# First and second keys loaded over 128 partitions, last heads' grams in banks of their own, first solution scaled in pieces on GpSimd

### What does this kernel compute?

```python
def _attn_ref(q, k, v, beta):            # batch 4, heads 8, 768 steps, head size 48
    k_n = k / (np.linalg.norm(k, axis=-1, keepdims=True) + 1e-06)
    for t in range(S):
        kt, vt, bt = (k_n[:, :, t], v[:, :, t], beta[:, :, t, None])
        y[:, :, t] = np.einsum('bhd,bhde->bhe', q[:, :, t], state)
        v_old = np.einsum('bhde,bhd->bhe', state, kt)
        state = state + bt[:, :, :, None] * np.einsum('bhd,bhe->bhde', kt, vt - v_old)
...
h = (x @ w1) * (x @ w2) @ w3;  x = h @ w_out          # 3072 tokens, 384 -> 1024 -> 384
...
# soft mixture of 8 experts with 4 slots each: softmax over tokens into the slots,
# two expert products with a relu between, softmax over slots back to the tokens
```

### What does the change do?

The first keys (stretch 0) go as eight transfers over all 128 partitions (rows 48 to 63 of each half are filled with bytes that nobody reads), the keys of stretch 1 as two such transfers in place of eight over 48 partitions. The second half of stretch 0's values is issued behind w1 and w2. The first grams of heads 6 and 7 go to pK and pY, so that VectorE takes heads 0 to 5 of the four tiles in four operations and the last two heads of all tiles in one. The first solution is no longer scaled whole: R is multiplied on GpSimd by the norm and by the scale, TM's tiles 1 to 3 are scaled there after the transpose, the diagonal of ones is set on GpSimd early. The three matmuls on Macc wait for three points of the solve. ScalarE's first conversion of w1 stands between its second and third copy of stretch 1's grams.

```diff
+AWAKE_AT = (11, 5, 0)
+EARLY = H - 2
...
+        def kq_wide(n, p, x, f0, f1):
+            src = bass.AP(kq.tensor, kq[n, 0, 0, x * (KQ_W // 2) + f0:].offset, [[D * KQ_W, 2], [KQ_W, 64], [1, f1 - f0]])
+            return KQ[p][:, x].rearrange("p h c t -> p (h c t)")[:, f0:f1], src
...
             for i in range(H // 2):
-                sp.dma_start(*kq_piece(0, 0, i, 0)).then_inc(kq_first[i], 16)
+                sp.dma_start(*kq_wide(0, 0, 0, 512 * i, 512 * i + 512)).then_inc(kq_first[i], 16)
...
             load_w3t(1)
-            reload_kq(1, 1)
-            load_kv(0, 0)
+            for x in range(2):
+                sp.dma_start(*kq_wide(1, 1, x, 0, KQ_W // 2)).then_inc(kq_in[1][x], 16)
+            kv_pieces(0, 0, (0,))
             sp.dma_start(w_raw[0], w1.rearrange("(c p) f -> p c f", p=128)).then_inc(w12_in[0], 16)
             sp.dma_start(w_raw[1], w2.rearrange("(c p) f -> p c f", p=128)).then_inc(w12_in[1], 16)
+            kv_pieces(0, 0, (1,))
...
                 if is_first(n):
-                    pool.wait_ge(x_link, 2)
+                    pool.wait_ge(prep_link, X_LINK)
+                    nc.gpsimd.memset(X.rearrange("p i j -> p (i j)")[:, 0:C * C:C + 1], 1.0).then_inc(diag_one, 1)
+                    pool.wait_ge(nrm_done, 1)
+                    pool.wait_ge(kv_in[0][0], landed(0, 0))
+                    rows0 = R[:, 0].rearrange("p (h d) -> p h d", h=H)
+                    nc.gpsimd.tensor_tensor(rows0, KV[0][:, 1, 0], nrm[0][:, 0].unsqueeze(2).broadcast_to([128, H, D]),
+                                            ALU.mult).then_inc(r_part, 1)
+                    pool.wait_ge(r_part, 1)
+                    pool.wait_ge(beta_turned, 1)
+                    nc.gpsimd.tensor_tensor(rows0, rows0, turned_scale[:, 0].unsqueeze(2).broadcast_to([128, H, D]),
+                                            ALU.mult).then_inc(r_done, 1)
+                    pool.wait_ge(tm_done, 1)
+                    late = TM[0][:, H:]
+                    by = turned_scale[:, 1:].rearrange("p s h -> p (s h)").unsqueeze(2).broadcast_to([128, 3 * H, C])
+                    nc.gpsimd.tensor_tensor(late, late, by, ALU.mult).then_inc(tm_scaled, 1)
                     values(1, STEPS)
                     return
...
             for i in range(STEPS):
                 gram_out(1, i, first_gram[1][i])
                 pt_copy(1, i)
-            w_high(0)
+                if i == 1:
+                    w_high(0)
...
             for i in range(STEPS):
-                first_keys(i, first_gram[0][i])
+                first_keys(i)
+            last_keys()
+            dve.wait_ge(gs_part, STEPS)
             set_up(0, 0, 0)
             set_up_root(0)
             set_up_rest(0, 0, 0)
+            nc.vector.transpose(turned_scale[:].rearrange("p a b -> p (a b)"), sys_s[:, 4]).then_inc(beta_turned, 1)
             solve_first()
-            r_rows(0, 0, 0, 0)
-            scale(0)
             turn_back(0, 0)
...
                 for pair in range(2):
-                    gram_products(0, pair, first_gram[0][2 * pair:2 * pair + 2], 2 * i, 2 * i + 2)
+                    if 2 * i < EARLY:
+                        last = gram_products(0, pair, first_gram[0][2 * pair:2 * pair + 2], 2 * i, 2 * i + 2)
+                    else:
+                        last = gram_products(0, pair, [pK, pY], 2 * i, 2 * i + 2,
+                                             lambda s, h: 256 * (s % 2) + 64 * (h - EARLY))
...
-            for sem_, i in ((r_done, 1), (x_link, 1), (x_link, 2)):
-                pe.wait_ge(sem_, i)
+            for left in AWAKE_AT:
+                pe.wait_ge(prep_link, X_LINK + 2 * (C - 2) - left)
                 mm(pK[:], ident[:], Macc[:, 0:HF], start=True, stop=True)
```

More of the change, by code:

```diff
@@ L42, with landed @@
 KM_COPIES = 3
+AWAKE_AT = (11, 5, 0)
+EARLY = H - 2
 Y_BESIDE = (2, 5, 7, 9, 10, 11, 14, 17, 19, 21)
 SPREAD = {1: (2, 6, 4, 6, 4, 7, 2, 5), 2: (5, 4, 4, 5, 4, 4, 4, 6), 3: (5, 2, 8, 4, 4, 4, 4, 5), 4: (3, 4, 5, 6, 4, 7, 2, 5)}
-def landed(k):
-    return 80 * (k + 1)
+def landed(k, half):
+    return (16, 64)[half] * (k + 1)
 def x_left(t):
@@ L60, in keys_landed @@
 def keys_landed(p, k):
-    return 64 * (k + p)
+    return 64 * k + 16 * p
 def pool_base(n):
@@ L173, in delta_moe_kernel @@
         sys_s = sb("sys_s", [128, 6, C])
+        turned_scale = sb("turned_scale", [128, STEPS, H])
         nrm = [sb(f"nrm{i}", [128, STEPS, H]) for i in range(2)]
@@ L234, in delta_moe_kernel @@
         kq_first = [sem(f"kq_first{i}") for i in range(H // 2)]
-        kv_in = [sem("kv_in0"), sem("kv_in1")]
+        kv_in = [[sem(f"kv_in{p}{half}") for half in range(2)] for p in range(2)]
         beta_in, phi_in, wot_in = sem("beta_in"), sem("phi_in"), sem("wot_in")
@@ L249, in delta_moe_kernel @@
         x_link = sem("x_link")
+        first_done, gs_part, pt_part, diag_one, beta_turned, r_part, tm_scaled = (sem(x) for x in ("first_done", "gs_part", "pt_part", "diag_one", "beta_turned", "r_part", "tm_scaled"))
         a_ps = sem("a_ps")
@@ L297, in kq_piece, with late_grams @@
                     kq[n, r].rearrange("d (x q f) -> d q x f", x=2, q=H // 2)[:, q])
+        def late_grams(c0):
+            return pKY.rearrange("p k (s h c) -> p (k s) h c", s=2, h=4)[:, :, 0:H - EARLY, c0:c0 + C]
         def up_bank(t, half, w):
@@ L345, in _, with kv_pieces @@
         def _(sp):
-            def kv_pieces(n, p):
+            def kv_pieces(n, p, halves=(0, 1)):
                 src = kv[n].rearrange("p (a s f) -> p a s f", a=2, s=STEPS)
@@ L350, in kv_pieces @@
                 half = STEPS // 2
[L351 to L356, removed]
+                if 0 in halves:
+                    sp.dma_start(dst[:, :, 0:half], src[:, :, 0:half]).then_inc(kv_in[p][0], 16)
+                if 1 in halves:
+                    for b in range(B):
+                        sp.dma_start(dst[quad(quarter(half, b)), :, half:],
+                                     src[quad(b), :, half:]).then_inc(kv_in[p][1], 16)
             def load_w3t(i):
@@ L373, in _ @@
             load_w3t(1)
-            reload_kq(1, 1)
-            load_kv(0, 0)
+            for x in range(2):
+                sp.dma_start(*kq_wide(1, 1, x, 0, KQ_W // 2)).then_inc(kq_in[1][x], 16)
+            kv_pieces(0, 0, (0,))
             sp.dma_start(w_raw[0], w1.rearrange("(c p) f -> p c f", p=128)).then_inc(w12_in[0], 16)
             sp.dma_start(w_raw[1], w2.rearrange("(c p) f -> p c f", p=128)).then_inc(w12_in[1], 16)
+            kv_pieces(0, 0, (1,))
             sp.wait_ge(part_ps, 2)
-            load_kv(1, 1)
+            kv_pieces(1, 1)
             def reload(n, p):
@@ L473, in values @@
                     pool.wait_ge(nrm_done, n + 1)
-                    pool.wait_ge(kv_in[p], landed(k))
+                    for half in range(2):
+                        if s1 > 2 * half:
+                            pool.wait_ge(kv_in[p][half], landed(k, half))
                     v = KV[p][:, 1, s0:s1].rearrange("p a b d -> p (a b) d")
@@ L499, in prep @@
                 if n == 1:
-                    pool.wait_ge(x_link, 2 * n + 2)
+                    pool.wait_ge(x_link, 2 * n)
                 values(1, STEPS)
@@ L515, in gram_out @@
             def gram_out(n, i, bank):
-                act.wait_ge(gram_done, n * STEPS + 2 * (i // 2 + 1))
+                act.wait_ge(gram_done, (n - 1) * STEPS + 2 * (i // 2 + 1))
                 s = GRAM_ORDER[i]
@@ L544, in key_merge @@
                 elif s == 0:
-                    act.wait_ge(kq_in[n % 2][r], keys_landed(n % 2, n // 2))
+                    for x in range(2):
+                        act.wait_ge(kq_in[n % 2][x], keys_landed(n % 2, n // 2))
                 if g > 1:
@@ L589, in _ @@
             for i in range(H // 2):
-                act.dma_start(*kq_piece(0, 0, i, 1)).then_inc(kq_first[i], 16)
+                act.dma_start(*kq_wide(0, 0, 1, 512 * i, 512 * i + 512)).then_inc(kq_first[i], 16)
             for b in range(B):
@@ L602, in _ @@
             for i in range(STEPS):
-                act.wait_ge(gs_done, i + 1)
-                pt_copy(0, i)
+                act.wait_ge(gs_part, i + 1)
+                nc.scalar.activation(PT[0][:, GRAM_ORDER[i], 0:EARLY],
+                                     first_gram[0][i][:].rearrange("p (h i) -> p h i", h=H)[:, 0:EARLY, C:2 * C],
+                                     ACT.Copy).then_inc(pt_part, 1)
+            act.wait_ge(gs_done, STEPS)
+            act.wait_ge(pt_part, STEPS)
+            nc.scalar.activation(PT[0][:, :, EARLY:],
+                                 late_grams(C),
+                                 ACT.Copy).then_inc(pt_raw, STEPS)
             def w_high(i):
@@ L731, in r_rows @@
             def r_rows(g, p, s, n):
[L732 to L739, removed]
                 dve.wait_ge(ks_done, g)
@@ L766, in mask_pt, with first_keys, last_keys @@
                                         ALU.mult).then_inc(pt_mask, 1)
```

(58 more changed lines are left out.)

### Where does the old version spend its time?

How to read it: one execution, slowest core, us unless ns; L and a number is a source line. 1 busy time by engine, 2 the same in 40 slices (tenths; PEclk the granted TensorE clock), 3 DMA queues, 4 the chain that set the end, 5 groups by cost and what they waited for, 6 DMA issues and landing times.

```text
span 487.6 us, 21398 instructions
## 1 busy us (share of the span) xinstructions
PE 446.4 (92%) x9729; PEld 322.8 (66%) x9729; DVE 236.8 (49%) x499; ACT 226.6 (46%) x408; POOL 183.8 (38%) x329
## 2 busy tenths in 40 slices
PE   4554899999999999999999999999999999999982
PEld 3323458777877878788677877777877778754442
DVE  3899677454643547344384316554353422244123
ACT  1222656454646455555364565555554564224112
POOL 1001399821388502887018881158830000000000
PEclk9975899999999999999999999999999999999997
DMA  8999503330005400065000541000094046599949
GB/s 190 386 248 305 142 3 82 79 107 5 3 15 119 132 6 3 3 132 132 4 3 4 122 118 27 4 5 3 9 387 171 3 175 196 195 416 426 423 175 372
DMA packets 21002, 64.96 MB, mean 133 GB/s; under 512 B 2352, under 2 KB 3760, under 8 KB 20016
## 3 DMA queue, kind: packets, MB, share of 16 engines
q1 hardware_dynamic: 20208, 62.71, 39.7%
q10 hardware_dynamic: 704, 0.89, 0.8%
HBM read 58.87 MB, written 4.72 MB: 130 GB/s over the span
## 4 chain that ended last, share of the span: by engine, by line
PE 83%; DMA 6%; SPq 5%; issue 2%; DVE 2%; ACT 1%; DVEq 0%
PE pB L1215 20%; PE pA L1215 20%; PE pKY L1117 5%; PE pD L1151 4%; PE pKY L1132 4%; PE pKY L1166 4%; DMA step_slab<-e_dram 3%; PE pT L1247 3%; PE pG L1247 3%; DMA arena<-kq_dram 3%; PE pD L1255 3%; SPq L366 2%; PE pT L1101 2%; PE pT L1178 2%; SPq L359 1%
## 5 line engine op out<-in xcount | busy, mean ns | idle before, releaser
L757 DVE TENSOR_TENSOR arena<-a_sb,pB 128x512 f32<-128x512 f32 x41 | 28.2, 688 | 137.6 <-PE pB L1215 134.7
L497 POOL TENSOR_TENSOR prod_p<-prep_slab 128x30 f32<-128x30 f32 (+9 forms) x150 | 75.4, 503 | 47.1 <-DVE prep_slab L826 36.1
L498 POOL TENSOR_TENSOR prep_slab<-prep_slab,prod_p 128x30 f32<-128x30 f32 (+9 forms) x150 | 81.9, 546 | 11.8
L1215 PE MATMUL pB<-whi,xhi 128*128 128x512 f32 x135 | 55.6, 412 | 0.0
L1215 PE MATMUL pB<-whi,xlo 128*128 128x512 f32 x135 | 53.3, 395 | 0.0
L1215 PE MATMUL pB<-wlo,xhi 128*128 128x512 f32 x135 | 53.1, 394 | 0.0
L1215 PE MATMUL pA<-whi,xhi 128*128 128x512 f32 x135 | 50.5, 428 | 0.0
L536 ACT ACTIVATE step_slab<-pKY 32x384 f32<-32x384 f32 x88 | 42.3, 481 | 14.9 <-PE pKY L1166 13.1
L1215 PE MATMUL pA<-wlo,xhi 128*128 128x512 f32 x135 | 46.6, 398 | 0.0
L1215 PE MATMUL pA<-whi,xlo 128*128 128x512 f32 x135 | 46.6, 397 | 0.0
L564 ACT ACTIVATE a_sb<-pA 128x512 f32<-128x512 f32 x47 | 28.1, 598 | 19.9 <-PE pA L1215 19.1
(11 more groups left out here) (287 smaller groups left out, 879.0 us busy)
## 6 DMA issues: line engine op xcount, KB each, us to landing
arena<-e_dram SPq DMA_DIRECT2D x7, 1536.0 KB, 14.3
arena<-kq_dram SPq DMA_DIRECT2D x44, 192.0 KB, 5.5
late_w<-e_dram SPq DMA_DIRECT2D x4, 1536.0 KB, 10.8
arena<-kv_dram SPq DMA_DIRECT2D x6, 768.0 KB, 5.3
arena<-kv_dram SPq DMA_DIRECT2D x24, 192.0 KB, 5.7
arena<-w3t_dram SPq DMA_DIRECT2D x2, 2048.0 KB, 20.6
arena<-w_dram SPq DMA_DIRECT2D x1, 4096.0 KB, 14.1
out_dram<-late_w SPq DMA_DIRECT2D x6, 576.0 KB, 5.5
```

Source lines behind the costliest of these rows:

```text
L497: link(nc.gpsimd.tensor_tensor(pv, a, x, ALU.mult))
L498: link(nc.gpsimd.tensor_tensor(dst, dst, pv, ALU.add))
L757: nc.vector.tensor_tensor(ab_tile(s, p)[:, half * HF:(half + 1) * HF], a_sb[:], up_bank(t, half, 1), ALU.mult).then_inc(ab_done, 1)
L1215: last = mm(up_bank(t, half, w), lhs[:, c * 128:(c + 1) * 128], rhs[:, w, c, fc], start=(k == 0), stop=(k == 3 * KC - 1))
```

### How fast was the old version?

| what | before |
|---|---|
| time, median of 3 | 490.02 us (488.53 to 490.61) |
| the profiled execution: its time, its span | 489.3 us, 487.6 us |
| TensorE busy share of the span, mean granted clock | 92%, 0.973 |
| first grams start, one for each of the four pieces of keys | 5.33, 8.38, 10.45, 12.32 us |
| loads, GB/s: 0 to 10 us, 10 to 20, 20 to 30, 30 to 40, 40 to 47 | 171, 361, 319, 217, 338 |
| w1 and w2: issued, issue to landing | 27.0 and 28.4 us, 20.9 and 24.2 us |
| granted clock: 30 to 40 us, 40 to 47, 47 to 60, 60 to 75 | 0.72, 0.50, 0.83, 1.00 |
| first solution: VectorE's last of the 30 pairs ends | 44.3 us |
| first TM ends, TensorE's first solve_rows starts | 48.4 us, 52.0 us |
| stretch 1: GpSimd's first pair starts, its last ends | 57.1 us, 99.0 us |
| stretch 1: TM ends, VectorE's rows behind it end, solve_rows starts | 105.3 us, 106.1 us, 107.7 us |

### What was predicted before the run?

VectorE's chain from first grams to TM was taken to bound the kernel ahead of the main loop. TM 5.5 us earlier plus some 3 from idle-time matmuls made 8.5, capped at about 7.5: 482.5 us, between 479.5 and 487.

### Did it help?

The edit cost 15.0% of the run time.

The kernel after takes 562.51 us (median of 4 runs, 561.76 to 563.42) against 489.88 us of the kernel before (median of 4). The ratio is 1.150, with a 95% interval of 1.147 to 1.153: 72.6 us slower. Its profiled execution has a span of 560.5 us, 72.9 us more than before, at a mean granted clock of 0.953.

A forecast was written before the change was run, and what follows sets the result against it.

The forecast's parts named there:

- The first keys 2 us earlier: Ahead of the main loop: key loads over 128 partitions instead of 48 come faster, an estimated 2 us.
- Fewer operations behind the last grams, 1.3 us less: On VectorE's chain, four operations after the last grams become one of about 0.6 us: 1.3 us less.
- R, scaling and diagonal off the chain, 2.0 us: Behind the first solve, these operations (44.40 to 46.38 us) leave VectorE's chain: 2.0 us less.
- TM's transpose 0.8 us shorter without GpSimd beside it: At the end of the first solution: 2.03 us beside GpSimd's values, 1.25 without them, so 0.8 us less.
- GpSimd's two operations on R cost the solve 0.5 us: During the first solve: GpSimd's operations on R run beside it and may cost it 0.5 us.
- TM 5.5 us earlier: Ahead of solve_rows: the terms on VectorE's chain together bring TM 5.5 us earlier.
- a small transpose that came in: On VectorE's chain to TM: a small added transpose costs 0.2 us.
- TensorE's idle-time matmuls give back 3 us: Ahead of solve_rows: with new waits and earlier keys, the three end about when TM does, giving some 3 us.
- 8.5 us in all, capped to 7.5 by GpSimd: Whole kernel: 8.5 us gained, capped at about 7.5 because GpSimd's solve of stretch 1 moves only 5.5 to 6.
- its strongest way to the other side: First tiles: instruction-fetch stop or 0.5 clock, and w1's conversion delaying Z, eat the gain: 491 us; slower overall had 0.06.
- Idle-time matmuls that no longer warm TensorE: At the first tiles: part of the way to 491 us, TensorE running them at the 0.5 clock; no separate chance.

### Why was the prediction wrong?

**The main cause.** The prediction said 482.5 us and the kernel takes 562.5, because the new key loads were slow: they moved 51 to 54 GB/s. The step that failed is the price of these loads, forecast as a gain: "the keys come faster: loads over 128 partitions moved over 390 GB/s at their best, those over 48 about 210 [...] I estimate 2 us". Loads like those of w1 and w2 also fill 128 partitions, but their source begins with 128 rows. What counted here is not how many partitions are written but how the source's pattern starts. The wide key load names its source as 2 blocks of 64 rows, and in the changed kernel such loads, when alone, kept only 0.13 to 0.14 of the sixteen DMA engines busy. They cost nearly the whole loss: put alone into the kernel before, they took it from 488.5 to 559.2 us; with the key loads alone put back over 48 partitions the changed kernel took 493.1 us; with the same bytes to the same partitions as two transfers of 64 rows 496.3 us, and as one transfer of 128 even rows (the host pads the keys) 489.5 us.

The Trainium skill has a rule for this in "DMA: Bandwidth & Descriptors", section "Why a DMA increments its semaphore by 16 and not by 1": the number of engines is the largest up to 16 that divides the slowest dimension (other than 1) of both sides. By that rule 2 and 128 give two engines, and 0.125 of sixteen; the trace agrees with 0.13. It gives eight for a source of 8 times 16 rows, where the trace has a share near half, and sixteen for 64 as for 128. The fourth piece of the keys could be used at 47.5 us with 2, at 20.3 with 8, at 13.1 with 64 and at 11.3 with 128; the last two differ also in the number of transfers, eight against four on each queue.

**How 35 us became 73.** The grams are the products of keys with keys and queries; TM is the first solution, turned back, with which TensorE's solve_rows starts the main loop. The first keys were late by 35 us, and TM by 32 (80.7 against 48.4). The rest came from the order of the queue, which the prediction left out: SyncE's issues stood behind the slow loads (phi's issue took 10.0 us in place of 0.6), and the second keys, 2 MB at some 51 GB/s, are an estimated 41 us of transfer. They were ready at 110.5 us, before at 36.7. Ahead of solve_rows TensorE still had their grams and the three idle-time matmuls to do, so solve_rows started at 120.2 us and the first products with w1 at 124.8, 68.7 us later than before. The other 4.2 us show at GpSimd's solve of the second stretch: ScalarE now converts w1 between the second and third copy of those grams, so its wait for w1 held the third copy back to 120.2 us; the solve started at 131.7 us, 74.6 us later than before, and VectorE waited 2.3 us for its end. With the wide loads alone in the kernel before the third copy ran at 116.0 us, ahead of w1, the solve started at 127.3, and the span was 558.6 us and not 560.5. So at most 1.9 of the 4.2 us hang on this link; the rest is open.

**The first keys 2 us earlier: even with loads that work 1.0.** With the loads as 128 even rows the fourth piece's grams start at 11.3 us, before at 12.3.

**Fewer operations behind the last grams, 1.3 us less: right in kind, 0.8 measured.** With the loads as 128 even rows, from the start of the fourth piece's grams to VectorE's first transpose it is 2.0 us (11.28 to 13.27), before 2.8 (12.32 to 15.11).

**R, scaling and diagonal off the chain, 2.0 us: right.** The transpose starts 0.02 to 0.03 us behind the last operation of the solve, where it started 2.0 us behind it before.

**TM's transpose 0.8 us shorter without GpSimd beside it: wrong.** It took 1.90 us in the changed kernel with GpSimd idle, and 2.03 before. Compared with it was a transpose of the same size but another order of the output, which took 1.25 us. GpSimd beside it was not what made it long; that the order of the output is was not tested.

**GpSimd's two operations on R cost the solve 0.5 us: in kind right.** With 128 even rows the solve's operations of 34.73 and 35.67 us, beside them, took 0.92 and 0.91 us, their neighbours 0.40: 1.0 us.

**TM 5.5 us earlier: with loads that work, 2.8 us** (TM's transpose ended at 45.6 us, before at 48.4). The terms above give it: 1.0 and 0.8 and 2.0 and 0.1 us, less 1.0 for GpSimd and 0.2 for a small transpose that came in, are 2.7. **TensorE's idle-time matmuls give back 3 us: right.** In that run they ended at 45.0 us, before TM, and solve_rows started at 45.7 us, 6.2 us earlier than before, where the three in a row had held it to 52.0.

**8.5 us in all, capped to 7.5 by GpSimd: wrong even then.** Of the 6.2 us by which solve_rows started earlier, 5.8 were gone 13 us later. Of these, 2.9 us went to a stop of TensorE inside solve_rows, and 2.6 us to matmuls at the lower clock: granted 0.50 of full, the level of 1.2 GHz, from 52 to 56 us, where the kernel before had 1.00, 2.4 GHz. What the clock costs is shown: with eighteen idle-time matmuls in a row ahead of them, at a granted clock of 1.00, the products with w1 took 2.84 us and not 4.46. The prediction had both the stop and the clock, but only as its strongest way to the other side, with nothing of them in the sum. The change's gain ahead of the main loop was real and was given back there: the kernel with good loads took 489.5 us, no difference from before that can be told (1.0023, 0.9994 to 1.0053).

**Idle-time matmuls that no longer warm TensorE: not what happened.** With 128 even rows the three brought the clock to 1.00 for 44 to 50 us, and it fell behind the stop of 2.9 us. With the key loads put back over 48 partitions the three ran for 5.3 us right up to solve_rows, as in the kernel before (5.0 us), and the clock was 1.00 from 50 to 52 us; behind a stop of 1.43 us inside solve_rows it was at 0.50 again from 54 to 58 us, and the products with w1 took 4.41 us. The kernel before had no stop there and kept 1.00. So the lower clock came behind the stop in each of these traces; no run took the stop away and left the rest as it was.

**What stays open.** The stop is told by the profile as "issue", a wait for nothing that it shows. These traces fit a stop that takes both a certain place in the program and full DMA engines: the changed kernel and its variant with 128 even rows have the same program for TensorE, and in the first, at a DMA share of 0.15, solve_rows ran through in 0.88 us, while in the second, at 1.05, it stood for 2.94. The kernel before, whose program is another, ran through solve_rows at a share of 1.03. One packet of the instruction queue moved in the 2.9 us of the stop and none in the 2.9 us ahead of it, which fits a sequencer that waits for its instructions behind other loads; that was not tested. Nor is it known where the variant with 128 even rows loses its lead of 0.8 us at 107 us and ends with a span 1.1 us longer than before; the interval of its time includes no difference.

### What carries over to other kernels?

Before a load is changed, write down the outermost dimension of both its sides as issued (in these runs the source's was the small one), and look in the trace at the DMA share while it runs alone: 0.13, what two of sixteen engines would give, went with 51 GB/s though all 128 partitions were written. A load's rate may be borrowed only from one with the same form. And an earlier start is not yet a gain: here 5.5 of 6.2 us went to a stop of TensorE and to matmuls at the lower clock behind it. Read the durations at both clock levels, and price the stop, before such time is counted.

### What did the runs show of the hardware?

- A slow transfer holds up the issues behind it, not only the transfers: the issue of 48 KB took 10.03 us on SyncE's queue behind loads at 51 GB/s, and 0.59 us in the kernel before.
- A source with eight outermost steps gave up to 179 GB/s while alone, 3.5 times the rate of two.
- At a DMA share of 1.0, TensorE stood still for 1.4 to 6.1 us with nothing to wait for that the profile shows, most of it at one place of the program, early in the second half of the second grams: 6.11 us before, 3.90 with the keys over 48 partitions in the changed kernel, 3.88 with two transfers of 64 rows, 4.51 with 128 even rows. In the changed kernel, at a share of 0.72 from 112 to 116 us, it was 1.67 us.
- Behind a stop of 1.4 to 2.9 us inside solve_rows the granted clock fell from 1.00 to 0.50 in three variants, though the three idle-time matmuls had brought it to 1.00; the products with w1 behind it took 4.41, 4.46 and 5.49 us in place of 2.84.
